# Adding the state change of a block after the low part of g, instead of before it, on VectorE

**Profile.** One profiled execution on the slowest core, in us unless ns is written; L12 is line 12 of the kernel. 1 busy time (PEld: TensorE's weight loads), 2 busy tenths in 40 slices (PEclk: granted clock), 3 DMA queues, 4 the chain that ended last, 5 costly groups with the idle time before them and its releaser, 6 DMA issues.

```text
span 975.1 us, 22910 instructions
## 1 busy us (share of the span) xinstructions
PE 959.4 (98%) x9516; PEld 780.2 (80%) x9516; DVE 601.1 (62%) x1480; ACT 431.0 (44%) x735; POOL 41.9 (4%) x59
## 2 busy tenths in 40 slices
PE   7899999999999999999999999999999999999998
PEld 6688788777877877787778888888888888888887
DVE  7789798687978788889647763434334334333332
ACT  6667543453455435544545553333233333333333
POOL 5810000000000000000000000000000000000000
PEclk9999999999999999999999999999999999999999
DMA  8252141112012201110004411010010010000000
GB/s 264 78 175 66 59 125 42 30 42 85 35 34 76 74 15 34 48 55 2 2 25 150 162 32 65 1 66 1 1 65 1 0 65 1 33 1 1 33 1 32
DMA packets 28838, 50.65 MB, mean 52 GB/s; under 512 B 2368, under 2 KB 17728, under 8 KB 28736
## 3 DMA queue, kind: packets, MB, share of 16 engines
q1 hardware_dynamic: 28736, 49.19, 15.5%
HBM read 39.75 MB, written 9.44 MB: 50 GB/s over the span
## 4 chain that ended last, share of the span: by engine, by line
PE 87%; DVE 5%; ACT 5%; DMA 2%; issue 1%; SPq 1%; DVEq 0%; ACTq 0%
PE psum L1354 37%; PE psum L1330 37%; PE psum L1077 2%; PE psum L1163 2%; PE psum L1102 1%; PE psum L1214 1%; DVE act_g L1655 1%; ACT kn_sb L804 1%; PE psum L1221 1%; DMA ring<-in_v_s 1%; PE psum L1028 1%; PE psum L1246 1%; ACT act_g L890 1%; DVE diag L1472 1%; ACT u_sb L814 1%
## 5 line engine op out<-in xcount | busy, mean ns | idle before, releaser
L1330 PE MATMUL psum<-x_hi,w 128*128 128x512 f32 x1152 | 390.1, 394 | 0.0
L1354 PE MATMUL psum<-g_hi,w 128*128 128x512 f32 x1152 | 389.8, 393 | 0.0
L1330 PEld LDWEIGHTS psum<-x_hi,w 128*128 128x128 f32 x1152 | 216.1, 188 | 48.8
L1354 PEld LDWEIGHTS psum<-g_hi,w 128*128 128x128 f32 x1152 | 216.2, 188 | 48.3 <-issue 1.8
L1661 DVE TENSOR_TENSOR g_lo<-act_g,g_hi 128x512 fp32r<-128x512 f32 x192 | 132.3, 689 | 159.6 <-ACT g_hi L903 158.5
L1354 PE MATMUL psum<-g_lo,w 128*128 128x512 f32 x576 | 224.3, 389 | 0.0
L903 ACT ACTIVATE g_hi<-act_g 128x512 fp32r<-128x512 f32 x192 | 121.3, 632 | 232.7 <-PE psum L1354 170.5
L1330 PE MATMUL psum<-x_lo,w 128*128 128x512 f32 x576 | 223.9, 389 | 0.0
L1655 DVE TENSOR_TENSOR act_g<-act_g 128x512 f32<-128x512 f32 x96 | 66.4, 691 | 112.1 <-ACT act_g L896 112.1
L1354 PEld LDWEIGHTS psum<-g_lo,w 128*128 128x128 f32 x576 | 108.2, 188 | 21.3
L1330 PEld LDWEIGHTS psum<-x_lo,w 128*128 128x128 f32 x576 | 108.2, 188 | 21.3
(11 more groups left out here) (146 smaller groups left out, 617.7 us busy)
## 6 DMA issues: line engine op xcount, KB each, us to landing
kt_sb<-in_k_t SPq DMA_DIRECT2D x24, 256.0 KB, 4.2
qt_sb<-in_q_t SPq DMA_DIRECT2D x23, 256.0 KB, 3.4
ring<-in_v_s SPq DMA_DIRECT2D x24, 192.0 KB, 3.2
between_layers<-y_out SPq DMA_DIRECT2D x6, 768.0 KB, 4.9
x_sb<-between_layers SPq DMA_DIRECT2D x6, 768.0 KB, 5.6
result<-y_out SPq DMA_DIRECT2D x5, 768.0 KB, 3.9
gram_or_states<-in_k_s SPq DMA_DIRECT2D x15, 192.0 KB, 2.4
wi_st<-in_w_in SPq DMA_DIRECT2D x7, 384.0 KB, 3.8
```

What stands on the lines that cost most here:

```text
L1330: ins = pe.matmul(h_ps[n % 2][:, :], w_in_part(layer, f // GW, part)[:, kt, fs], x[:, kt, :], start=(at == 0), stop=(at == len(terms) - 1))
L1354: ins = pe.matmul(acc[kt][:, :], w_out_part(layer, f // GW, part)[:, f % GW, ds], g[n % 2][:, :], start=(f == 0 and j == 0), stop=(f == NF ...
```

**Timings so far.**

- median of 3 runs: 977.76 us
- profiled execution, its own time: 976.85 us
- its span in the profile: 975.1 us
- TensorE matmul busy: 959.4 us (98%)
- VectorE busy: 601.1 us (62%)
- ScalarE busy: 431.0 us (44%)
- GpSimd busy: 41.9 us (4%)
- VectorE busy in the stretch 200 to 450 us: 8 to 9 tenths
- TensorE granted clock: full in every slice

**Computes.**

```
for t in range(S):                                    # delta rule, S = 768, state [B=4, H=8, 48, 48]
    y[:, :, t] = einsum('bhd,bhde->bhe', q[:, :, t], state)
    v_old = einsum('bhde,bhd->bhe', state, kt)        # kt: key, normalised
    state = state + bt[..., None] * einsum('bhd,bhe->bhde', kt, vt - v_old)
x = y as (3072 tokens, 384)
h = x @ w_in                                          # w_in 384 x 2048
g = where(h >= 1, h, where(h <= -1, 0, (h + 1) ** 2 / 4))
x = g @ w_out                                         # w_out 2048 x 384
h = x @ w_in2;  g = maximum(h, 0) ** 2;  result = g @ w_out2
```

**Patch.**

`running_states(k)` is called at the end of VectorE's work of the same step, behind the second half of the inverse's work (`ahead(t, f, True)`), `g_low(n)` and the scaling of values. Before, it was called right behind `activated(n)`. Nothing is added or taken away, and the other engines' programs are the same.

```diff
                 ahead(t, f, False)
                 activated(n)
-                if changed_at(t, f) is not None:
-                    running_states(changed_at(t, f))
                 k = residual_at(t, f)
 ...
                 ahead(t, f, True)
 ...
                 g_low(n)
 ...
                 if t == 0 and inverse_at(t, f) == (2, 0):
                     diagonal(2)
+                k = changed_at(t, f)
+                if k is not None:
+                    running_states(k)
                 if t == NTT - 1 and f == NF - 2:
                     x_low(1, 0)
```

**After the run.** New time over old: 1.0088, so slower.

The changed kernel takes 986.64 us (median of 3 runs, 985.49 to 986.80) beside 977.76 us before: a ratio of 1.0088, 95% interval 1.0064 to 1.0110. It is slower by 8.9 us. The profiled execution took 987.83 us with a span of 986.1 us, 11.0 us more than the 975.1 us of before.

A forecast was written before the change was run, and what follows sets the result against it. The prediction took TensorE, busy for 98% of the span, to bound the kernel. Its terms, 3 x (0.65 + 1.55) = 6.6 us over tiles 1 to 3, gave 984.4 us, between 981.0 and 986.8.

The forecast's parts named there:

- TensorE bounds the kernel, so only a new wait of TensorE counts: Whole kernel: TensorE is busy 98% of the span; the change costs or gains only where TensorE comes to wait for VectorE.
- Step 8, 0.85 us at the substitution of step 9: Tiles 1 to 3: state change through at about 290.8, past the substitution's start at 289.99, a new TensorE wait of about 0.85 us.
- 0.2 us of it given back at the next solve: Solve behind that substitution: it waits 0.2 us for the residual now and would then find it done, returning about 0.2 us.
- Step 12, 1.55 us at the state outputs: Tiles 1 to 3: states ready 1.9 us later, at about 314.0, which is 1.55 us behind the state outputs' present start.
- Steps 6 and 10 stay inside the margin: Steps without a second half of the inverse's work: the shift of about 1.45 us stays inside the margin.
- The way to the other side: TensorE, held once, skips waits of 0.3 to 0.5 us and the next clamp starts sooner: the time could be 977.0 us.

**Why the prediction was right, and where it was short.**

The main cause: in steps 8 and 12 of tiles 1 to 3 the state change was moved to a place that lies behind the moment at which TensorE needs the states, and TensorE, which has almost no idle time, had to wait. It waits 2.2 us three times before the state outputs of step 13, where it had waited 0.5 us, and 0.8 us three times before the substitution of step 9, where it had not waited. With the state change of step 12 alone put back at its old place the kernel took 980.07 us, beside 988.90 us for the changed kernel and 978.11 us for the kernel before on the same chip. With those of steps 8 and 12 put back in these tiles it took 979.12 us beside 977.80.

The forecast was 984.4 us, between 981.0 and 986.8; measured were 986.64, close to the upper end. The direction and the mechanism were right; a term for TensorE's clock was missing. That the time still fell inside the range was in part luck: when both kernels were run again, the changed one took 10.8 us more (988.90 beside 978.11), and the upper end of the range is 9.0 us above the kernel before.

TensorE runs the same instructions in the same order in both kernels, so the starts of the same instruction in the two traces can be subtracted; delays "by the starts" are read that way. Point by point:

- **"TensorE bounds the kernel, so only a new wait of TensorE counts."** Right for the waits, short by the clock. VectorE does the same work in both kernels (600.9 and 601.1 us busy), and by the starts all the difference arises at the places where TensorE waits and in the matmuls right behind the longest of the waits.
- **Step 8, 0.85 us at the substitution of step 9.** Right: 0.84 us by the starts, in each of tiles 1 to 3. The states had been ready 1.87 us before TensorE came for them; a transpose of 2.0 us and the low part of g of 0.65 us were put ahead of them. That it fits to 0.01 us is luck: the figures as written (288.2 + 0.65 + 1.9) give 290.75, which is 0.76 us behind 289.99. The sum was rounded up, and it left out the 0.15 us that pass between the end of the state change and TensorE's start (198.20 to 198.35 in the changed kernel).
- **0.2 us of it given back at the next solve.** Nearly: 0.28 us. The solve of step 10 had waited 0.2 us for the residual, and coming later it waits no more.
- **Step 12, 1.55 us at the state outputs.** Nearly: 1.70 us. The margin was 0.39 us, and the state change came 1.84 us later, where 1.9 had been expected (317.14 in the changed kernel beside 310.13, less the 5.17 us by which that kernel was behind already). The time from its end to TensorE's start is 0.26 us in the changed kernel (222.27 to 222.53), and the sum had put nothing there: 1.84 - 0.39 + 0.26 is 1.71. Putting only the inverse's work, 1.25 us, ahead of the state change gave a delay of 1.1 us and a kernel of 981.31 us beside 978.11, so the delay follows the length of what stands ahead.
- **"Steps 6 and 10 stay inside the margin."** Right for the states, wrong as a claim that they cost nothing. In step 10 there is no other work between the maximum and the low part, so VectorE idles 0.70 us until ScalarE has made the high part; before, the state change had filled that gap. The residual of step 11 is then late and the solve of step 12 comes 0.30 us later in each tile, 0.9 us in all. With the state changes of steps 8 and 12 put back, this term stood alone, at 0.43 to 0.47 us per tile by the starts and 1.3 us in the time.
- **The clock.** The forecast had no term for it. The profiled execution is 11.0 us longer than the one of before, against 6.6 us in the sum, and the clock is 3.2 of the missing 4.4 us. Behind the 2.2 us wait the granted clock fell to 0.50 (1.2 GHz) in two of the three tiles, in both profiled executions of the changed kernel, and the matmuls of that stretch took 1.5 to 1.8 us longer each time. That the idle time brings it on was tested: with two matmuls of 128 x 512 filling most of the wait, the state outputs started at the same time in tile 1, the clock stayed full in all three tiles, and the kernel took 984.89 us instead of 988.90. The Trainium skill, "TensorE: Matmul & The Clock Gate", section "What's actually happening", says that a hardware block sets the clock by how busy TensorE has been of late; by that rule the traces agree.

The waits alone come to 7.7 us by the starts (0.84 - 0.28 + 0.30 + 1.70 in each of three tiles), against 6.6 us in the forecast's sum; the rest is the clock, 3.2 us in the first profiled execution and 3.4 us in the second. Times differ between executions of the same program: the changed kernel's medians were 986.64 and 988.90 us, and the profiled execution, at 987.83, was above the first. How often the clock fell in the executions that were only timed is not known: their mean clock does not tell it, since in the kernel before it lies between 0.991 and 1.0 as well. Why it never fell in tile 3 stays open.

- **The way to the other side**, an earlier low part of g that would let later steps start sooner, did not come. TensorE never waited for the low part before, and VectorE now waits 174.8 us in all for the high part, 158.5 before: it only arrives there earlier. TensorE did skip its three waits of 0.5 us before the state outputs, but inside a longer one; the 1.70 us are what is left after that.

**What to carry to other kernels.**

When an instruction is moved later on an engine that is not the bottleneck, find the one instruction of the bottleneck engine that needs its result and read the margin, the time from the end of the producer to the start of the consumer, at every place where the pair stands: here it was 1.87 us in one step and 0.39 us in another, and most of the cost came from the two steps in which other work came ahead of it. Add the time from the producer's end to the consumer's start, 0.15 and 0.26 us here. Then look at what the moved instruction had covered: a gap that it filled may open (0.70 us here), and delay something with no link to it. A new wait of TensorE as long as the 2.2 us here has to be costed with the slower matmuls that can follow it, 1.5 to 1.8 us each time.

**What was not expected of the hardware.**

A single idle stretch of 2.2 us, in a TensorE that is otherwise busy without a break, was followed by a granted clock of 0.50 in four of six cases (three tiles in each of two profiled executions); behind stretches of 1.6 us it did not fall in any of three, nor in any of three where all but the last 0.5 us was filled with other matmuls. These are counts of single cases, and no threshold follows from them. The step from 1.6 to 2.2 us of idle time thus cost 0.6 us by itself and 1.5 to 1.8 us more wherever the clock fell. Matmuls whose product nobody reads, put in front of a wait that this order of work can't avoid, made the kernel 4.0 us faster (988.90 to 984.89 us), of which 3.4 us are the clock by the starts.
